# Queries and keys of a windowed attention stored as one 2 KB or 3 KB row for each partition and tile, with the stationary queries read at a stride of eight

## The chip, the cores and the metric

The kernel runs on one core of one Trainium2 chip. Its time is the device time of one execution in microseconds (us). The engines are TensorE (PE for its matmuls, PEld for its weight loads), VectorE (DVE), ScalarE (ACT), GpSimd (POOL) and SyncE (SP). Lower is better.

## The reference, cut to what matters

Three stages follow one another: attention over a causal window of 64 positions, a dense mixture of four experts, and a mixture of eight experts in which every token goes to one. Batch 2, 8 heads, 576 positions and 64 elements a head make N = 1152 tokens of D = 512 elements. Everything is float32.

```python
def _attn_ref(q, k, v):
    scores = scale * np.matmul(q, k.transpose(0, 1, 3, 2))
    rel = pos[:, None] - pos[None, :]
    mask = (rel >= 0) & (rel < window)
    scores = np.where(mask, scores, -1000000000.0)
    ...
    return np.matmul(attn, v).astype(np.float32)
```

The result, as 1152 rows of 512, goes through `out += p[:, e:e + 1] * (np.maximum(x @ w1[e], 0.0) @ w2[e])` for four experts, and then each row for which `x @ w_skip` is positive gets the gated product of its best one of eight experts added. The change touches only how `q` and `k` of the attention reach the chip and how they are read there.

## The kernel before, in words

**Tiles.** The tokens are cut into NT = 9 tiles of 128. A pair of heads fills the 128 partitions (64 elements each), so a tile has PAIRS = 4 pairs and the attention has 36 steps `p`, four for each tile. In a step TensorE makes the scores of one pair in two halves of 64 queries (L1068 to L1071): the stationary operand is `qz`, 128 columns, which hold the 64 queries of the first head and the 64 queries of the second; the moving operand is `kt`, 128 keys of the 192 that the tile can see. `qz` is zero where a head's columns meet the other head's partitions, so one matmul serves both heads. Each of these float32 matmuls shows as two MATMUL and two LDWEIGHTS records in the profile; a step has four of each, the attention 144.

**The layout.** `qz` (L215) is `[P, 3, PAIRS, HALVES, 2, WINDOW]`: three tiles in rotation, then pair, half, head, and the 64 queries next to one another. The host sends `q` as partition, tile, pair, query. `load_queries` (L318 to L321) brings one head's 64 partitions of a tile: on the SBUF side these are 8 pieces of 64 elements (256 bytes) with the other head's zeros between them. `kt` (L216) is `[P, 3, PAIRS, KEYS]`; `load_keys` (L347 to L357) brings 4 pieces of 192 elements (768 bytes) to each partition, from a `k` whose rows are all 1152 tokens. The zeros of `qz` are written once, for the first tile by VectorE (L1006, L1007), for the others by GpSimd (L456).

**Who issues the loads.** SyncE's queue issues nearly all of them in the written order of L369 to L384: keys and queries of tile 0, values of tile 0, queries and keys of tile 1, two pieces of the first weights, values of tile 1, two more pieces, and so on. One half of the queries of tile 0 is issued by ScalarE's queue. A tile's queries and keys count on one semaphore, `keys_landed`, for which TensorE waits at the first pair of the tile (L1060 to L1062).

**The order of the work.** TensorE starts with 9 filler matmuls (L1058, called as `fill(FILL_FIRST)`), which read no input. Then comes the prologue: 8 attention steps (two tiles) and the steps that finish them, one filler between any two. A step goes from TensorE (scores) to VectorE (mask and row minimum, L817), ScalarE (exponential, L626), VectorE (division, L827 to L829), TensorE (transpose, L1085), ScalarE (copy, L602), TensorE (product with the values, L1111) and ScalarE and VectorE (`xt_hi`, `xt_lo`). Between these steps ScalarE also rounds the first halves of four weight pieces (L602, `w_hi_a<-raw`), and GpSimd makes their low parts (L489). The dense product of expert 0 starts when those and `xt_hi` are there (L1181 to L1198). The other 28 attention steps are put between the matmuls of expert 0 (`beside_first`). After them nothing reads `qz` or `kt`.

**All later work** is the dense products (L1172), which split each float32 operand into a high and a low part and take three matmuls, the routing, and the products of the eight experts (L1261).

Of the kernel before, what the change touches and what calls it, by code (L numbers as in the profile page):

```python
# [13 lines left out]
P = 128  # L14
WINDOW = 64
# [4 lines left out]
def build_block(nc, q, k, v, dp, w1, w2, w_gate_skip, u1, u2, out):  # L20
# [4 lines left out]
    N, D = v.shape  # L25
    NT = N // P
    HD = 64
    HEADS = D // HD
    PAIRS = HEADS // 2
# [4 lines left out]
    HALVES = P // WINDOW  # L34
    KEYS = P + WINDOW
# [114 lines left out]
    with ExitStack() as ctx:  # L150
        def sb(name, shape, dt=F32, scope=ctx):
            return scope.enter_context(nc.sbuf_tensor(name, shape, dt))
# [59 lines left out]


        with ExitStack() as dense:
            qz = sb("qz", [P, 3, PAIRS, HALVES, 2, WINDOW], scope=dense)  # L215
            kt = sb("kt", [P, 3, PAIRS, KEYS], scope=dense)  # L216
            vt = sb("vt", [P, 2, HALVES, D], scope=dense)
            least = sb("least", [P, BUFFERS], scope=dense)
            sums = sb("sums", [P, BUFFERS], scope=dense)
            sb("unused_c", [P, 112], scope=dense)  # L220
            prob = sb("prob", [P, BUFFERS, P], scope=dense)
            prob_t = sb("prob_t", [P, 2, HALVES, P], scope=dense)
            xt_hi = sb("xt_hi", [P, KC, N], F32R, scope=dense)
            xt_lo = sb("xt_lo", [P, KC, N], F32R, scope=dense)
            ht_hi = sb("ht_hi", [P, FC, CN], F32R, scope=dense)
            ht_lo = sb("ht_lo", [P, FC, CN], F32R, scope=dense)
# [23 lines left out]
        zeroed, zeroed_more = sem("zeroed"), sem("zeroed_more")  # L250
# [66 lines left out]

        def load_queries(engine, t, j):  # L318
            own = slice(HD * j, HD * j + HD)
            engine.dma_start(qz[own, t % 3, :, :, j, :].rearrange("p a s n -> p (a s) n"),  # L320
                             q[own, t].rearrange("p a (s n) -> p (a s) n", s=HALVES)).then_inc(keys_landed[t % 3], 16)  # L321

        @block.sync
        def _(sp):
            def weights(matrix, e, before=None, pieces=range(KC), ring=raw, landed=raw_landed):


                for i in pieces:
                    if before is not None:

                        sp.wait_ge(before[0], before[1] * KC + (i + 1))
                    dst = ring[:, i, :]
                    if matrix is w1 or matrix is u1:
                        src = matrix[bass.ds(e, 1), P * i:P * i + P, :].rearrange("e p f -> p (e f)")
                    else:
                        dst = dst.rearrange("p (j d) -> p j d", j=2)
                        src = matrix[bass.ds(e, 1), 2 * P * i:2 * P * i + 2 * P, :].rearrange("e (j p) d -> p (e j) d", p=P)
                    sp.dma_start(dst, src).then_inc(landed[i], 16)

            def store(t):  # L340

                sp.wait_ge(y_added, NT * (E1 - 1) + t + 1)
                if t == NT - 1:
                    sp.wait_ge(last_x_half, 1)
                sp.dma_start(out[P * t:P * t + P, :], x[:, t, 0:D]).then_inc(out_stored, 16)

            def load_keys(t):  # L347

                if t >= 3:

                    sp.wait_ge(scores_ready, PAIRS * (t - 2))
                b, n0 = t % 3, P * t
                for j in range(2):
                    load_queries(sp, t, j)
                lo = max(0, n0 - WINDOW)
                sp.dma_start(kt[:, b, :, lo - (n0 - WINDOW):KEYS],
                             k[:, lo:n0 + P].rearrange("(a p) n -> p a n", p=P)).then_inc(keys_landed[b], 16)  # L357

            def load_values(t):

                if t >= 2:

                    sp.wait_ge(pv_done, PAIRS * (t - 1))
                for half in range(HALVES):
                    n0 = P * t + WINDOW * (half - 1)
                    lo = max(0, n0)
                    sp.dma_start(vt[lo - n0:P, t % 2, half, :], v[lo:n0 + P, :]).then_inc(values_landed[t % 2], 16)

            sp.dma_start(kt[:, 0, :, WINDOW:KEYS],  # L369
                         k[:, 0:P].rearrange("(a p) n -> p a n", p=P)).then_inc(keys_landed[0], 16)  # L370
            load_queries(sp, 0, 0)
            load_values(0)
            load_keys(1)
            weights(w1, 0, pieces=(0, 1))
            load_values(1)
            weights(w1, 0, pieces=(2, 3))
            load_keys(2)
            load_values(2)
            load_keys(3)
            weights(w2, 0, (w1_split, 0))  # L380
            load_values(3)
            for t in range(4, NT):
                load_keys(t)
                load_values(t)  # L384
            sp.dma_start(w_route[:], w_gate_skip).then_inc(wr_landed, 16)
            weights(w1, 1, (w2_split, 0))
            weights(w2, 1, (w1_split, 1))

            sp.wait_ge(xg_clear, 2)
            blank = x_sorted.rearrange("(p n) c -> p n c", p=P)  # L390
            for n0 in range(0, ROWS // P, BLANKS):
                n = min(BLANKS, ROWS // P - n0)
                sp.dma_start(blank[:, n0:n0 + n, :],
                             xg[:].unsqueeze(1).broadcast_to([P, n, D + 2])).then_inc(rows_blank, 16)
            with sp.Fori(2, E1) as e:
                weights(w1, e, (w2_split, e - 1))
                weights(w2, e, (w1_split, e))
            weights(u1, 1, (w2_split, E1 - 1))
            for t in range(CT):
                store(t)  # L400

            for i in range(KC):
                weights(u1, 0, (w1_split, E1), pieces=(i,))
                if i < CT:
                    store(CT + i)

            sp.wait_ge(h_ready, E1 * CHUNKS * FC + MORE_BLOCKS)
            weights(u2, 1, pieces=(0, 1), ring=raw_third, landed=third_landed)
            weights(u2, 0, (w1_split, E1 + 1), pieces=(0,))
            weights(u2, 1, pieces=(2, 3), ring=raw_third, landed=third_landed)  # L410
            weights(u2, 0, (w1_split, E1 + 1), pieces=(1,))
            store(2 * CT)
            weights(u2, 0, (w1_split, E1 + 1), pieces=(2,))
            store(2 * CT + 1)
            weights(u2, 0, (w1_split, E1 + 1), pieces=(3,))
            store(2 * CT + 2)
            weights(u1, 2, (w2_split, E1))

            sp.wait_ge(listed, 16 * NT)
            sp.wait_ge(out_stored, 16 * NT)  # L420
            sp.wait_ge(xs_ready, 1)
            weights(u2, 2, ring=raw_more, landed=more_landed)
            with sp.Fori(3, E2) as e:
                weights(u1, e, (w1_split, e + (E1 - 1)))
                weights(u2, e, (w2_split, e + (E1 - 1)), ring=raw_more, landed=more_landed)
# [3 lines left out]
        def _(pool):  # L429
# [8 lines left out]
            g = nc.gpsimd  # L438
# [14 lines left out]
            pool.wait_ge(masks_made, 2)  # L453
            for b in (1, 2):
                for j in range(2):
                    g.memset(qz[HD * j:HD * j + HD, b, :, :, 1 - j, :], 0.0).then_inc(zeroed_more, 1)  # L456
                    pool.wait_ge(zeroed_more, 2 * b - 1 + j)

            step(g.memset(xr[:, 1, :], 1.0))
# [320 lines left out]
        def _(dve):  # L780
            d = nc.vector
# [221 lines left out]


            d.memset(xr[:, 0, :], 0.0).then_inc(filler_made, 1)
            d.memset(qz[HD:P, 0, :, :, 0, :], 0.0).then_inc(zeroed, 1)  # L1006
            d.memset(qz[0:HD, 0, :, :, 1, :], 0.0).then_inc(zeroed, 1)  # L1007
            d.memset(kt[:, 0, :, 0:WINDOW], 0.0).then_inc(zeroed, 1)
            d.memset(vt[0:WINDOW, 0, 0, :], 0.0).then_inc(zeroed, 1)
            dve.wait_ge(masks_made, 1)  # L1010
# [40 lines left out]
        def _(pe):  # L1051
# [8 lines left out]
            def scores(p):  # L1060
                t, a = p // PAIRS, p % PAIRS
                if a == 0:  # L1062
                    pe.wait_ge(keys_landed[t % 3], 16 * 3 * (t // 3 + 1))
                if p == PAIRS:
                    pe.wait_ge(zeroed_more, 4)
                if p >= 2:

                    pe.wait_ge(scores_masked, 2 * p - 2)  # L1068
                for half in range(HALVES):
                    last = mm(ps_s[:, p % 2, P * half:P * half + P],  # L1070
                              qz[:, t % 3, a, half].rearrange("p j n -> p (j n)"),  # L1071
                              kt[:, t % 3, a, WINDOW * half:WINDOW * half + P], start=True, stop=True)
                last.then_inc(scores_ready, 1)
                if p == PROLOGUE - 1:
                    turn_probs(EARLY)
# [299 lines left out]
```

## Time and profile before

| | us |
|---|---|
| median of 3 runs | 633.48 |
| lowest and highest | 633.44, 634.48 |
| the profiled execution | 634.98 |
| its span, first to last instruction | 633.4 |
| TensorE busy in the span | 620.8 (98%) |
| weight loads busy | 552.8 (87%) |

The span is what the views of the trace cover; 1.6 us of the profiled execution lie around it. The mean granted clock is 0.995. A busy time of TensorE is the union of its matmul records, whose ends are modelled and overlap, so the distance from one start to the next says more than the length of one record.

### The profile page before, as it was taken

The numbers are of one execution on the slowest core, as the hardware profiler recorded it, in microseconds if no ns is written. First come the engines' busy times: TensorE is split into PE (matmuls) and PEld (weight loads), VectorE is DVE, ScalarE is ACT, GpSimd is POOL, SyncE is SP. The second block draws the span as 40 slices with busy tenths as digits, with TensorE's granted clock in tenths as the row PEclk, the third lists the DMA queues.
The fourth block names the chain that finished last, engine by engine and source line by source line (L and its number), as shares of the span: only waits on it lengthen the run. The fifth ranks groups of instructions, "written<-read, shape, count | busy, mean of one in ns | idle before, by whom it ended". The sixth has DMA issues, their size and how long they took to land.

```text
span 633.4 us, 9693 instructions
## 1 busy us (share of the span) xinstructions
PE 620.8 (98%) x3431; PEld 552.8 (87%) x3432; DVE 291.8 (46%) x760; ACT 245.5 (39%) x520; POOL 77.2 (12%) x121
## 2 busy tenths in 40 slices
PE   8999999999999999999999999999999999999995
PEld 7889999898989898989899998989878888888884
DVE  5576556524512124512124334344477744771681
ACT  5765546422402013301113221322345754773771
POOL 6660000000000000000000001000011321231231
PEclk9999999999999999999999999999999999999999
DMA  8744134006999994210002331033666858693551
GB/s 274 213 122 134 48 103 147 22 1 215 235 272 225 269 245 154 93 40 0 0 0 66 101 101 76 1 127 101 193 218 251 266 145 259 201 353 83 168 155 22
DMA packets 51314, 90.27 MB, mean 143 GB/s; under 512 B 13128, under 2 KB 17736, under 8 KB 51280
## 3 DMA queue, kind: packets, MB, share of 16 engines
q1 hardware_dynamic: 47088, 82.15, 43.6%
q0 software_dynamic: 3520, 7.53, 4.9%
q8 instruction: 20, 0.33, 0.2%
q10 hardware_dynamic: 672, 0.15, 0.1%
q14 instruction: 14, 0.11, 0.0%
HBM read 64.15 MB, written 27.08 MB: 144 GB/s over the span
## 4 chain that ended last, share of the span: by engine, by line
PE 95%; DVE 2%; ACT 1%; issue 1%; DMA 1%; POOL 0%; SPq 0%; POOLq 0%; DVEq 0%; ACTq 0%
PE ps_h L1172 31%; PE ps_y L1172 30%; PE ps_y L1261 10%; PE ps_h L1261 10%; PE ps_s L1070 2%; PE ps_o L1115 2%; PE ps_s L1276 2%; PE ps_s L1149 1%; PE ps_t L1085 1%; PE ps_h L1196 1%; PE ps_t L1250 1%; DMA qz<-q 1%; PE ps_t L1137 1%; ACT prob L626 0%; PE ps_h L1058 0%
## 5 line engine op out<-in xcount | busy, mean ns | idle before, releaser
L699 ACT ACTIVATE ht_hi<-ps_h 128x384 fp32r<-128x384 f32 (+1 forms) x104 | 48.5, 467 | 236.0 <-PE ps_h L1172 229.0
L1172 PE MATMUL ps_h<-xt_hi,w_hi_a 128*128 128x384 f32 (+1 forms) x400 | 131.0, 327 | 0.0
L1172 PE MATMUL ps_h<-xt_hi,w_lo_a 128*128 128x384 f32 (+1 forms) x400 | 129.4, 324 | 0.0
L1172 PE MATMUL ps_h<-xt_lo,w_hi_a 128*128 128x384 f32 (+1 forms) x400 | 129.4, 323 | 0.0
L1172 PE MATMUL ps_y<-w_hi_a,ht_hi 128*128 128x512 f32 x288 | 115.5, 401 | 0.0
L1172 PE MATMUL ps_y<-w_hi_a,ht_lo 128*128 128x512 f32 x288 | 112.7, 391 | 0.0
L1172 PE MATMUL ps_y<-w_lo_a,ht_hi 128*128 128x512 f32 x288 | 112.5, 391 | 0.0
L930 DVE SCALAR_TENSOR_TENSOR ht_lo<-ps_h,ht_hi 128x384 fp32r<-128x384 f32 (+1 forms) x104 | 54.7, 526 | 119.1 <-ACT ht_hi L699 118.9
L1172 PEld LDWEIGHTS ps_h<-xt_hi,w_hi_a 128*128 128x128 f32 x400 | 75.4, 188 | 0.5 <-DVE ht_lo L930 0.2
L1172 PEld LDWEIGHTS ps_h<-xt_lo,w_hi_a 128*128 128x128 f32 x400 | 75.4, 188 | 0.4
L1172 PEld LDWEIGHTS ps_h<-xt_hi,w_lo_a 128*128 128x128 f32 x400 | 75.3, 188 | 0.0
L1172 PEld LDWEIGHTS ps_y<-w_hi_a,ht_lo 128*128 128x128 f32 x288 | 54.1, 188 | 11.6
L1172 PEld LDWEIGHTS ps_y<-w_lo_a,ht_hi 128*128 128x128 f32 x288 | 54.2, 188 | 9.8
L1172 PEld LDWEIGHTS ps_y<-w_hi_a,ht_hi 128*128 128x128 f32 x288 | 54.2, 188 | 9.6
L494 POOL DMA_INDIRECT x_sorted<-x,dest x9 | 9.2, 1026 | 418.0 <-DVE dest L899 418.0
L795 DVE TENSOR_TENSOR w_lo_a<-raw,w_hi_a 128x1024 fp32r<-128x1024 f32 x44 | 52.8, 1222 | 14.6 <-ACT w_hi_a L602 14.5
L954 DVE SCALAR_TENSOR_TENSOR x<-ps_y,probs_e,x 128x512 f32<-128x512 f32 x26 | 19.5, 751 | 82.6 <-PE ps_y L1172 82.5
L602 ACT ACTIVATE w_hi_a<-raw 128x1024 fp32r<-128x1024 f32 (+1 forms) x56 | 53.8, 991 | 3.0 <-PE ps_y L1172 1.6
L626 ACT ACTIVATE prob<-prob,least 128x128 f32<-128x128 f32 x72 | 28.3, 394 | 32.2 <-DVE least L817 31.8
L795 DVE TENSOR_TENSOR hs_lo<-ps_s,hs_hi 128x512 fp32r<-128x512 f32 x24 | 16.5, 689 | 36.3 <-ACT hs_hi L602 36.3
L817 DVE CUSTOM_DVE_ANT_0 prob<-ps_s,mask 128x128 f32<-128x128 f32 x72 | 18.0, 287 | 16.1 <-PE ps_s L1070 15.8
L1070 PE MATMUL ps_s<-kt,qz 128*128 128x128 f32 x144 | 23.8, 290 | 0.6 <-DMA qz<-q 0.6
(176 smaller groups left out, 836.7 us busy)
## 6 DMA issues: line engine op xcount, KB each, us to landing
raw<-u SPq DMA_DIRECT2D x36, 512.0 KB, 4.4
x_sorted<-xg SPq DMA_DIRECT2D x4, 4112.0 KB, 43.1
raw<-w SPq DMA_DIRECT2D x32, 512.0 KB, 4.4
x<-u SPq DMA_DIRECT2D x24, 512.0 KB, 6.1
vt<-v SPq DMA_DIRECT2D x17, 256.0 KB, 2.9
xg<-x_sorted POOLq DMA_DIRECT2D x13, 257.0 KB, 5.6
kt<-k SPq DMA_DIRECT2D x8, 384.0 KB, 4.2
x_sorted<-xg SPq DMA_DIRECT2D x1, 2313.0 KB, 44.9
```

What stands on the lines that cost most here:

```text
L602: return a.activation(dst, src, ACT.Copy)
L626: a.activation(own, own, ACT.Exp, bias=least[:, u % BUFFERS:u % BUFFERS + 1], scale=-1.0, accum_out=sums[:, u % BUFFERS:u % BUFFERS + 1]). ...
L699: a.activation(ht_hi[:, pos, 0:P * tiles], ps_h[:, pos % 2, 0:P * tiles], ACT.Relu).then_inc(h_hi_done, 1)
L795: return d.tensor_tensor(dst, src, hi.bitcast(F32), ALU.subtract)
L817: d.tensor_tensor_reduce(out=prob[:, u % BUFFERS, :], in0=ps_s[:, p % 2, P * half:P * half + P], in1=mask[:, int(m), :], scale=SCALE, scal ...
L930: d.scalar_tensor_tensor(out=ht_lo[:, pos, 0:cn], in0=ps_h[:, pos % 2, 0:cn], scalar=0.0, in1=ht_hi[:, pos, 0:cn].bitcast(F32), op0=ALU.ma ...
L954: d.scalar_tensor_tensor(out=x[:, t, 0:D], in0=ps_y[:, t % 2, :], scalar=p_e, in1=x[:, t, 0:D], op0=ALU.mult, op1=ALU.add).then_inc(y_adde ...
L1070: last = mm(ps_s[:, p % 2, P * half:P * half + P], qz[:, t % 3, a, half].rearrange("p j n -> p (j n)"), kt[:, t % 3, a, WINDOW * half:WIND ...
L1115: last = mm(output_bank(r)[:, P * (2 * (r % 2) + half):P * (2 * (r % 2) + half) + P], vt[:, t % 2, half, P * a:P * a + P], prob_t[:, r % 2 ...
L1172: ins = mm(dst, hi_lo[l], rhs_hi_lo[r], start=(first and n == 0), stop=(last and n == 2))
L1261: ins = mm(dst, hi_lo[l][:, b, :], rhs_hi_lo[r][b], start=(first and n == 0), stop=(last and n == len(todo) - 1))
L1276: last = turn(ps_s[:, half, P * i:P * i + P], hs[:, P * f:P * f + P], ident[:])
```

## The change

`qz` becomes `[P, 3, 2, WINDOW, PAIRS, HALVES]`: head, query, pair, half. All of a partition's queries of a tile are then one run of 512 elements (2 KB), and the zeros beside it another. The host sends `q` in that order. The 128 stationary columns of a matmul, which lay next to one another, now lie 8 elements (32 bytes) apart. The host also sends `k` cut into tiles of 192 keys with their overlap, so that a partition's keys of a tile are one run of 768 elements (3 KB); only the first tile keeps four pieces of 512 bytes. Bytes, transfers, matmuls and waits keep their number and order.

```diff
-            qz = sb("qz", [P, 3, PAIRS, HALVES, 2, WINDOW], scope=dense)
+            qz = sb("qz", [P, 3, 2, WINDOW, PAIRS, HALVES], scope=dense)
...
         def load_queries(engine, t, j):
             own = slice(HD * j, HD * j + HD)
-            engine.dma_start(qz[own, t % 3, :, :, j, :].rearrange("p a s n -> p (a s) n"),
-                             q[own, t].rearrange("p a (s n) -> p (a s) n", s=HALVES)).then_inc(keys_landed[t % 3], 16)
+            engine.dma_start(qz[own, t % 3, j].rearrange("p n a s -> p (n a s)"),
+                             q[own, t].rearrange("p n a s -> p (n a s)")).then_inc(keys_landed[t % 3], 16)
...
-                b, n0 = t % 3, P * t
+                b = t % 3
                 for j in range(2):
                     load_queries(sp, t, j)
-                lo = max(0, n0 - WINDOW)
-                sp.dma_start(kt[:, b, :, lo - (n0 - WINDOW):KEYS],
-                             k[:, lo:n0 + P].rearrange("(a p) n -> p a n", p=P)).then_inc(keys_landed[b], 16)
+                sp.dma_start(kt[:, b].rearrange("p a n -> p (a n)"),
+                             k[:, t].rearrange("p a n -> p (a n)")).then_inc(keys_landed[b], 16)
...
-            sp.dma_start(kt[:, 0, :, WINDOW:KEYS],
-                         k[:, 0:P].rearrange("(a p) n -> p a n", p=P)).then_inc(keys_landed[0], 16)
+            sp.dma_start(kt[:, 0, :, WINDOW:KEYS], k[:, 0, :, WINDOW:KEYS]).then_inc(keys_landed[0], 16)
...
-                    g.memset(qz[HD * j:HD * j + HD, b, :, :, 1 - j, :], 0.0).then_inc(zeroed_more, 1)
+                    g.memset(qz[HD * j:HD * j + HD, b, 1 - j], 0.0).then_inc(zeroed_more, 1)
...
-            d.memset(qz[HD:P, 0, :, :, 0, :], 0.0).then_inc(zeroed, 1)
-            d.memset(qz[0:HD, 0, :, :, 1, :], 0.0).then_inc(zeroed, 1)
+            d.memset(qz[HD:P, 0, 0], 0.0).then_inc(zeroed, 1)
+            d.memset(qz[0:HD, 0, 1], 0.0).then_inc(zeroed, 1)
...
                     last = mm(ps_s[:, p % 2, P * half:P * half + P],
-                              qz[:, t % 3, a, half].rearrange("p j n -> p (j n)"),
+                              qz[:, t % 3, :, :, a, half].rearrange("p j n -> p (j n)"),
                               kt[:, t % 3, a, WINDOW * half:WINDOW * half + P], start=True, stop=True)
...
+    window = P // 2
+    columns = np.maximum(P * np.arange(N // P)[:, None] + np.arange(-window, P)[None, :], 0)
+    k_tiles = k.transpose(1, 3, 0, 2).reshape(H * HD // P, P, N)[:, :, columns].transpose(1, 2, 0, 3)
     arrays = {
-        "q": q.transpose(1, 3, 0, 2).reshape(H * HD // P, P, N // P, P).transpose(1, 2, 0, 3),
-        "k": k.transpose(1, 3, 0, 2).reshape(H * HD, N),
+        "q": q.transpose(1, 3, 0, 2).reshape(H * HD // P, P, N // P, P // window, window).transpose(1, 2, 4, 0, 3),
+        "k": k_tiles,
```

## Rows read from the trace of the kernel before

**Rows 1.** The page: busy time of TensorE, and all DMA packets by size.
```profile
PE 620.8 (98%) x3431; PEld 552.8 (87%) x3432; DVE 291.8 (46%) x760; ACT 245.5 (39%) x520; POOL 77.2 (12%) x121
DMA packets 51314, 90.27 MB, mean 143 GB/s; under 512 B 13128, under 2 KB 17736, under 8 KB 51280
```

**Rows 2.** Stages: busy us (count) of each engine, granted clock, DMA share, GB/s.
```profile
0.00:6.00 6.00, 4.21 (x18) 3.93 (x19) 1.91 (x6) 1.30 (x2) 4.13 (x16) 1.00 0.64 163
6.00:22.50 16.50, 15.49 (x136) 12.81 (x136) 10.41 (x59) 12.17 (x47) 9.70 (x23) 1.00 0.94 300
22.50:60.00 37.50, 36.05 (x257) 33.18 (x257) 25.39 (x107) 24.14 (x79) 16.73 (x24) 1.00 0.48 143
60.00:120.00 60.00, 59.75 (x434) 55.71 (x433) 36.75 (x175) 31.66 (x118) 0.00 (x0) 1.00 0.29 92
```

**Rows 3.** The chain of waits, 0 to 50 us: start, length, what.
```profile
1.48 4.46 DMA qz<-q
...
6.07 1.19 PE ps_s L1070 x4
...
7.69 0.87 PE ps_s L1070 x4
8.58 0.29 DVE prob L817
...
22.56 0.39 ACT xt_hi L602
```

**Rows 4.** Timeline of TensorE's matmuls: start, length, first to last of a run.
```profile
1.30 4.21 PE L1058 MATMUL ps_h<-xr 128*128 128x128 f32 x18 [1.30 <-DVE xr L1005]
6.07 1.19 PE L1070 MATMUL ps_s<-kt,qz 128*128 128x128 f32 x4 [0.56 <-DMA qz<-q]
```

**Rows 5.** DMA issues on the page: size, median us from issue to landing.
```profile
kt<-k SPq DMA_DIRECT2D x1, 256.0 KB, 3.1
```

**Rows 6.** Timeline of SyncE's queue, 0 to 6 us: start, time to issue.
```profile
1.48 0.72 SPq L320 DMA_DIRECT2D qz<-q  x1
2.25 1.24 SPq L367 DMA_DIRECT2D vt<-v  x2
3.53 1.29 SPq L320 DMA_DIRECT2D qz<-q  x2
...
5.53 1.08 SPq L338 DMA_DIRECT2D raw<-w  x2
```

**Rows 7.** The DMA view of 3.5 to 4.85 us (first) and 9.5 to 10.9 us.
```profile
q1 hardware_dynamic: 561, 0.23, 77.4%
...
q1 hardware_dynamic: 186, 0.53, 100.0%
```

**Rows 8.** The DMA view of 5.5 to 5.9 us: the first weight piece's landing.
```profile
raw<-w SPq DMA_DIRECT2D x1, 512.0 KB, 6.4
```

**Rows 9.** Timelines of ScalarE (first) and GpSimd, 0 to 24 us.
```profile
7.76 0.40 ACT L626 ACTIVATE prob<-prob,least 128x128 f32<-128x128 f32 x1 [4.05 <-DVE least L817]
...
12.47 0.61 ACT L602 ACTIVATE w_hi_a<-raw 128x512 fp32r<-128x512 f32 x1
...
18.40 2.96 POOL L489 TENSOR_TENSOR w_lo_a<-raw,w_hi_a 128x256 fp32r<-128x256 f32 x4 [1.69 <-ACT w_hi_a L602]
```

**Rows 10.** Weight loads grouped by line and shape: count, busy us, mean ns.
```profile
L1070 PEld LDWEIGHTS ps_s<-kt,qz 128*128 128x128 f32 x144 | 21.5, 202 | 2.4 <-issue 0.8
L1115 PEld LDWEIGHTS ps_o<-prob_t,vt 128*128 128x128 f32 x112 | 14.8, 191 | 2.1 <-issue 2.0
L1276 PEld LDWEIGHTS ps_s<-ident,hs 128*128 128x128 f32 x96 | 11.9, 141 | 3.2 <-ACT hs L707 0.2
...
L1111 PEld LDWEIGHTS ps_o<-prob_t,vt 128*64 128x64 f32 x32 | 1.3, 136 | 0.7 <-issue 0.7
```

**Rows 11.** Timeline of the weight loads, in the prologue and in the dense stage.
```profile
7.27 0.97 PEld L1070 LDWEIGHTS ps_s<-kt,qz 128*128 128x128 f32 x4
...
27.79 0.54 PEld L1070 LDWEIGHTS ps_s<-kt,qz 128*128 128x128 f32 x4
```

## The prediction

> **What bounds the kernel now.** The first thing to read is the busy time: TensorE is busy for 620.8 of 633.4 us [rows 1]. So the time changes where TensorE gets more or less to do, or where it waits. The next view is the one by stages. The attention, the only part touched, lies in the first 120 us, and in its last 60 us TensorE is busy for 59.75 us at a granted clock of 1.00 [rows 2]. Transfers there take a DMA share of 0.29: whatever queries and keys cost after the first 22.5 us is hidden, and only what TensorE does itself counts. In the prologue, 6 to 22.5 us, the DMA share is 0.94 at 300 GB/s, so transfers are worth looking at [rows 2].
>
> The chain of waits then tells what sets the start. It goes through a load of queries: issued at 1.48 us, 4.46 us to its landing, then the first scores at 6.07 us [rows 3]. The timeline shows how long TensorE stood still for that: its fillers run from 1.30 for 4.21 us, to 5.51, and the next matmul comes 0.56 us later, released by that load [rows 4]. From 6.07 to 8.58 the chain is on TensorE, then it passes through VectorE and ScalarE, and it ends in `xt_hi` at 22.56, after which the dense matmuls begin [rows 3]. ScalarE, the busiest helper, starts its first exponential at 7.76 and is busy for 12.17 of the 16.5 us [rows 2, 9]. A chain of dependent steps with no slack behind a load moves as a whole with that load.
>
> **The transfers.** The queries move in 18 loads of 64 partitions, 8 pieces of 256 bytes each: 9216 of the 13128 packets under 512 bytes [rows 1]. They become 18 x 64 = 1152 packets of 2 KB; the eight later key loads go from 512 packets of 768 bytes to 128 of 3 KB. The price of a packet comes from two stretches. One has 561 packets of 410 bytes on average in 77.4% of 16 engines for 1.35 us: 16.7 us, 30 ns each. The other has 186 of 2850 bytes in 100% of 16 engines for 1.4 us: 22.4 us, 120 ns each [rows 7]. A line through both gives 15 ns for a packet and 0.037 ns for a byte; so 24 ns at 256 bytes, 43 at 768, 91 at 2 KB, 129 at 3 KB (estimates). A load of queries costs 512 x 24 / 16 = 0.77 us before and 64 x 91 / 16 = 0.36 after; a load of keys 1.38 and 1.03. Issuing it took SyncE 0.72 us in the first case; a load of values with plain rows takes 1.24 / 2 = 0.62 at the same place [rows 6], so 0 to 0.1 us may be saved, and I take 0.
>
> Tile 0 needs two such loads, which share the 16 engines: 0.8 us less before the later one lands. It landed at 1.48 + 4.46 = 5.94; it will land at about 5.1. The keys of tile 0, whose packets do not change, land after 3.1 us, before that [rows 5]. Even if the estimate is off by half, the queries land by 5.55, about when the fillers end at 5.51, so TensorE stands still for 0.56 us less and no more: the fillers are next in its queue and cannot be shortened. Bounds: 0, if packets of queries were not what delayed the load, and 0.77 us, if the next matmul starts one filler spacing (4.21 / 18 = 0.23 us) after the last filler's start rather than at its modelled end. I take 0.6, near the idle time itself.
>
> **Does the rest of the prologue follow?** Its other input is the first weights, and the first piece is the closest: issued at 5.53, landed after 6.4 us at 11.9, used by ScalarE at 12.47 [rows 6, 8, 9]. Ahead of it in the queue stand four query loads and one key load, which give back 4 x 0.41 + 0.35 = 2.0 us of DMA time, so it comes earlier by more than its user. The low parts on GpSimd end at 18.40 + 2.96 = 21.36, 1.2 us before `xt_hi` [rows 3, 9], and they hang on ScalarE, which moves too. So 0.6 us survives to the dense stage. Waits for mask and zeros are unchanged: the same bytes are set by the same instructions, in one run instead of pieces, at 0 (gain or loss of 0.1 us behind the 4.2 us of fillers). Copies on the later queue: 0, hidden by the dense stage at a DMA share of 0.48 and 0.29 [rows 2]; they would only count if that cover went.
>
> **The stationary read.** All 144 weight loads of the scores now fetch each element 32 bytes after the last. Nothing in this trace reads a stationary operand in that way, so the price has to be bounded. First, is a load hidden? 64 columns take 136 ns and 128 take 191 [rows 10]: 55 ns for 64 columns, so 110 ns of each 128-column load are the fetch. Four loads take 0.54 us in the dense stage, 0.12 us from one to the next [rows 11]: the fetch fills its slot, and a longer one lies openly on TensorE's path. Second, can it be longer? Against it: the loads for transposes, also 128 columns of float32, take 141 ns [rows 10], 50 ns less for the same bytes. So the memory can hand out an element twice as fast as a plain float32 load takes it, and even if each distant element cost two of those beats, the plain load would not notice. The early loads agree: 0.97 us for four at 7.27 against 0.54 later [rows 11], so the load's pace is that of the array's side, not of the memory. Lower bound 0 (a shorter load would be no gain, because four matmuls of 128 columns fill the same slots), upper bound a fetch of twice the length. I take 0, by the transposes, the nearest row that shows the reading side alone.
>
> **Sum.** Transfers -0.6, stationary read 0, all else 0: the profiled execution of 634.98 would become 634.4. It is 1.5 us above the median of 633.48, so for the median the sum is 632.9. A measurement of this kernel can tell 0.2%, 1.3 us, from no change; this is no change.
>
> **Rival A, slower: the fetch takes twice as long.** Each of the 144 loads then takes 110 ns more. In the dense stage there are 28 x 4 = 112 of them. The first of every four can be fetched under the longer matmul before it, so between 3 and 4 of each four count: 28 x 3.5 x 0.11 = 10.8 us (9.2 to 12.3). Of the 32 in the prologue, 12 run at half pace anyway and part of the rest waits for ScalarE: 0 to 3.5, I take 1.8. With the 0.6 gained: +12.0, 645.5 us (641.5 to 648). It decides from the point where the fetch of a strided column passes 0.86 ns (55 / 64); every further 0.1 ns costs 144 x 128 x 0.1 = 1.8 us. For it speaks that the slots are full, against it the transposes. The Trainium skill ("Advanced Engine Details and Errata", SBUF Cachelines) has a rule that speaks for it: the on-chip memory has lines of 16 bytes, at least two hits on a line are needed to absorb the access latency, and an access pattern that takes another line each time is slowed. Read literally, this puts the result at rival A's time; read as two beats for a line, it agrees with the transposes.
>
> **Rival B, faster: the matmuls of the scores reach their full pace earlier.** In the prologue four score matmuls take 0.87 us on the chain at 7.69 [rows 3], 0.22 us each, against 0.12 in the dense stage [rows 11], though the view by stages grants 1.00, the 2.4 GHz level, in both [rows 2]. TensorE had been busy for 4.21 us, idle for 0.56 and busy again. Without the pause the fast pace may come at once. Then the 2.5 us of the chain from 6.07 to 8.58 shrink to 1.3, and with the 0.6 before, 1.8 us go: 631.7 us. Against it: from 1.30 to 5.51 there was no pause and the pace was slow too. The Trainium skill ("TensorE: Matmul & The Clock Gate", What's actually happening) says that the throttled state is the default and that activity releases it, which would allow this.
>
> **Rival C: nothing changes at the start.** The wait was for latency and not for packets, and the median stays at 633.5. It counts as no change too.
>
> **How the numbers follow.** Forecast 0.50 (632.9), rival A or a smaller part of it 0.30, rival B 0.14, rival C 0.06. Faster by over 0.2%: rival B and a little of the forecast's upper gains, 0.15. Within 0.2%: 0.55. Slower: 0.30. The likeliest case's own range is 632.5 to 633.6. The range over cases has to reach into rival A, since leaving it out would leave 3 in 10; it goes from rival B with its margin, 631.3, to 647.0, which leaves out only the top of A and what is beyond B.
>
> **What would show it.** Right: the idle time before the first scores, released by the load of queries, is gone or below 0.1 us; first scores at about 5.4; `xt_hi` near 22.0; loads of `qz` still 0.12 us apart with a mean near 202 ns; packets under 512 bytes down by about 9200. Rival A: four loads of `qz` in the dense stage take about 0.98 us instead of 0.54, and every attention step is longer by 0.4 us to the same matmuls. Rival B: four score matmuls before 8 us in about 0.45 us. The prediction is wrong if strided loads lengthen at all, or if the weights' landing rather than `xt_hi` releases the dense stage.

## The result and the profile after

The changed kernel takes 644.09 us (median of 5 runs, 643.97 to 645.53) against 633.48; the ratio is 1.0167, 95% interval 1.0153 to 1.0181. The forecast of 632.9 with no difference was wrong, and rival A, 645.5, was the case that came. The profiled execution took 644.06 us with a span of 642.5.

The page of the changed kernel and its view by stages (columns as in [rows 1, 2]):

```profile
PE 631.9 (98%) x3431; PEld 566.1 (88%) x3432; DVE 293.0 (46%) x760; ACT 246.3 (38%) x520; POOL 77.7 (12%) x121
DMA packets 40178, 90.27 MB, mean 141 GB/s; under 512 B 3912, under 2 KB 4424, under 8 KB 40144
...
22.50:60.00 37.50, 36.94 (x242) 35.11 (x241) 23.42 (x101) 22.61 (x72) 16.81 (x24) 1.00 0.41 126
60.00:120.00 60.00, 60.00 (x399) 57.43 (x399) 32.89 (x149) 27.62 (x105) 0.00 (x0) 1.00 0.31 97
```

TensorE is busy for 11.1 us more, with the same number of instructions. The packets under 512 bytes fell from 13128 to 3912, exactly the 9216 of the queries. The granted clock is 1.00 in these stages and in the two of the prologue, as before: the lost time is not a lower clock. Between 22.5 and 120 us TensorE gets through 641 matmul records where it was 691 [rows 2].

The two profiled executions differ by 9.1 us and the medians by 10.6. The 1.5 us between these lie in the trace of before, far behind the attention, where the granted clock was low for some 3 us:

```profile
474.00:476.00 2.00, 2.00 (x11) 2.00 (x11) 1.60 (x10) 0.00 (x0) 0.33 (x1) 0.52 0.45 176
```

From the last product of the attention to its end that execution took 510.3 us, the changed kernel's 508.7, and those of the six runs below that are compared in time took 508.6 to 509.1.

The weight loads by line and shape, which answer to [rows 10]; the last row is of the kernel before:

```profile
L1068 PEld LDWEIGHTS ps_s<-kt,qz 128*128 128x128 f32 x144 | 37.1, 329 | 1.3 <-issue 0.4
L1113 PEld LDWEIGHTS ps_o<-prob_t,vt 128*128 128x128 f32 x112 | 14.8, 191 | 0.3 <-issue 0.2
L1083 PEld LDWEIGHTS ps_t<-ident,prob 128*128 128x128 f32 x72 | 12.3, 188 | 1.1 <-DVE prob L827 0.6 <-issue 0.3
L1274 PEld LDWEIGHTS ps_s<-ident,hs 128*128 128x128 f32 x96 | 11.9, 140 | 3.2 <-ACT hs L705 0.2
...
L1085 PEld LDWEIGHTS ps_t<-ident,prob 128*128 128x128 f32 x72 | 8.8, 142 | 2.3 <-DVE prob L829 1.1 <-DVE prob L835 0.4 <-issue 0.3
```

The loads of `qz` take 329 ns instead of 202 on average (the median went from 192 to 335; the average before holds the slow early loads too). The loads of the transposes (`ps_t`) went from 142 to 188 on average: the first of the two that stand right behind the strided loads became longer, up to 272 ns, while the median stayed at 143. Loads of the same shape that follow no strided load stayed at 191 and 140. The timelines of the loads and of the matmuls (first lines of each) and the chain of waits show what that does to a step:

```profile
5.58 1.03 PEld L1068 LDWEIGHTS ps_s<-kt,qz 128*128 128x128 f32 x4 [0.36 <-issue]
...
25.37 1.03 PEld L1068 LDWEIGHTS ps_s<-kt,qz 128*128 128x128 f32 x4
```

```profile
1.30 4.21 PE L1056 MATMUL ps_h<-xr 128*128 128x128 f32 x18 [1.30 <-DVE xr L1003]
5.61 1.19 PE L1068 MATMUL ps_s<-kt,qz 128*128 128x128 f32 x4
6.63 0.39 PE L1056 MATMUL ps_h<-xr 128*128 128x128 f32 x2
```

```profile
7.02 0.95 PE ps_s L1068 x4
...
23.45 0.39 ACT xt_hi L600
23.98 1.67 PE ps_h L1194 x12
25.65 0.94 PE ps_s L1068 x4
...
43.96 0.83 PE ps_s L1068 x4
```

Four loads take 1.03 us instead of 0.54, so (1.03 - 0.335) / 3 = 0.23 us from one to the next instead of (0.54 - 0.192) / 3 = 0.12, in the prologue as in the dense stage. On the chain a step's scores take 0.94 us after matmuls of 256 columns and 0.83 after those of 512, under which the first load is fetched in part; it was 0.45 in both places. The pause before the first scores is gone: they start at 5.61, 0.46 us earlier than in [rows 4], with no idle time in front. By 23.45 that lead has become a lag of 0.89 us at `xt_hi` [rows 3].

**Where the 10.6 us are.** The dense stage starts 0.89 us later (23.98 against 23.09), and the last matmul of the attention with the values comes at 133.77 against 123.12, 10.65 us later. So the 28 steps inside the dense stage cost 9.76 us, 0.35 us each. That is less than what the scores of a step became longer: 12 steps by 0.49 and 16 by 0.38 us on the chain, 12.0 us together. Pauses of TensorE elsewhere in the stretch went from 1.14 us to none, which explains a part; some 1.1 us of the difference is not placed.

### The profile page after: what moved, and what is told of

It is laid out like the page before. It is cut to its first block, busy times and chain, and to the rows that moved or that the text cites. A ratio compares the mean times of both kernels' runs of the same rounds, so it can differ in the third digit from the quotient of the medians.

```text
span 642.5 us, 9693 instructions
## 1 busy us (share of the span) xinstructions
PE 631.9 (98%) x3431; PEld 566.1 (88%) x3432; DVE 293.0 (46%) x760; ACT 246.3 (38%) x520; POOL 77.7 (12%) x121
## 2 busy tenths in 40 slices
DMA packets 40178, 90.27 MB, mean 141 GB/s; under 512 B 3912, under 2 KB 4424, under 8 KB 40144
## 4 chain that ended last, share of the span: by engine, by line
PE 97%; DVE 1%; issue 0%; ACT 0%; POOL 0%; POOLq 0%; ACTq 0%
PE ps_h L1170 30%; PE ps_y L1170 30%; PE ps_y L1259 10%; PE ps_h L1259 10%; PE ps_s L1068 5%; PE ps_o L1113 2%; PE ps_s L1274 2%; PE ps_t L1083 1%; PE ps_s L1147 1%; PE ps_h L1056 1%; PE ps_h L1194 1%; PE ps_t L1248 1%; PE ps_t L1135 1%; POOL out L512 0%; PE ps_y L1109 0%
## 5 line engine op out<-in xcount | busy, mean ns | idle before, releaser
L1068 PE MATMUL ps_s<-kt,qz 128*128 128x128 f32 x144 | 38.6, 390 | 0.1
L1068 PEld LDWEIGHTS ps_s<-kt,qz 128*128 128x128 f32 x144 | 37.1, 329 | 1.3 <-issue 0.4
```

The costliest lines, as they stand in the source:

```text
L1068: last = mm(ps_s[:, p % 2, P * half:P * half + P], qz[:, t % 3, :, :, a, half].rearrange("p j n -> p (j n)"), kt[:, t % 3, a, WINDOW * hal ...
```

## The experiments

Each ratio is against the kernel before on the same chip.

**Another stride and another size of piece.** The first run puts the stationary columns 16 bytes apart, the second 8:

```diff
-            qz = sb("qz", [P, 3, 2, WINDOW, PAIRS, HALVES], scope=dense)
+            qz = sb("qz", [P, 3, HALVES, 2, WINDOW, PAIRS], scope=dense)
...
-                              qz[:, t % 3, :, :, a, half].rearrange("p j n -> p (j n)"),
+                              qz[:, t % 3, half, :, :, a].rearrange("p j n -> p (j n)"),
```

> The changed kernel with half, head, query, pair as the order of qz: the stationary columns are 4 elements (16 bytes) apart, the queries arrive in 2 pieces of 1 KB for each partition. Theory A (the fetch of a weight load is slowed when every element lies in another 16-byte line; The Trainium skill, Advanced Engine Details and Errata, SBUF Cachelines, would have it so): loads of qz stay at 335 ns and 0.23 us apart, 644 us as with a stride of eight. Theory B (the cost grows with the distance in bytes): about half of the 143 ns more, 0.17 us apart, 637 to 640 us. Theory C (the time is lost to the transfers or their timing and not to the stride): the time depends on the size of the pieces, 643 to 645 us, but with loads back at 192 ns.

```diff
-            qz = sb("qz", [P, 3, 2, WINDOW, PAIRS, HALVES], scope=dense)
+            qz = sb("qz", [P, 3, PAIRS, 2, WINDOW, HALVES], scope=dense)
...
-                              qz[:, t % 3, :, :, a, half].rearrange("p j n -> p (j n)"),
+                              qz[:, t % 3, a, :, :, half].rearrange("p j n -> p (j n)"),
```

> The changed kernel with pair, head, query, half as the order of qz: columns 2 elements (8 bytes) apart, the queries in 4 pieces of 512 bytes for each partition, the keys in rows of 3 KB. Theory A: two elements share a line, the loads are back at 192 ns and 0.12 us apart; 0.5 us or so of the pause before the first scores is kept, so 632.9 us (632.3 to 633.5), or 631.5 if the full pace of the score matmuls comes early and counts. Theory B: a quarter of the cost, 636 us. Theory C: 643 us or more.

Measured: 644.11 us at a stride of four (ratio 1.0154, 1.0135 to 1.0174) and 633.29 at two (0.9992, 0.998 to 1.0004). The queries' loads, minimum, median and maximum in ns, first at four and then at two:

```profile
L1068 PEld LDWEIGHTS ps_s<-kt,qz x144: 307/329/337, 6.3 to 127.4; 128*128 128x128 f32 x144
```

```profile
L1068 PEld LDWEIGHTS ps_s<-kt,qz x144: 193/196/198, 6.1 to 115.8; 128*128 128x128 f32 x144
```

A stride of four costs the same as one of eight, a stride of two nothing, though both carry the 3 KB rows of keys. Theory B (in step with the distance) and theory C (the transfers) fall; theory A stands, the cost is there when every element lies in another 16 bytes. The run with a stride of two shows one thing more: it kept its pause before the first scores (0.86 us, scores at 6.18), and its dense stage still began at 22.38, 0.71 us earlier than before. This bears on the start, below.

**The keys alone.** `k` is laid out as in the changed kernel, `q` and `qz` as before.

> The kernel before with the changed keys alone (rows of 3 KB from the second tile on), queries as before. All theories: loads of qz at 192 ns. The keys of the first tile and both its query loads are unchanged, so the pause of 0.56 us before the first scores stays and the time is 633.5 us. If the transfers behind the first tile mattered it would be below 632.9.

Measured: 633.68 us, ratio 0.9995 (0.998 to 1.0009). The keys' rows are worth nothing that shows. Its timelines of TensorE and ScalarE:

```profile
6.41 0.68 PE L1068 MATMUL ps_s<-kt,qz 128*128 128x128 f32 x4 [0.90 <-DMA qz<-q]
...
12.87 0.63 ACT L600 ACTIVATE w_hi_a<-raw 128x512 fp32r<-128x512 f32 x1 [0.84 <-DMA raw<-w]
```

The pause is there, even longer. But the four score matmuls take 0.68 us where they took 1.19 [rows 4]: the full pace had come early in this execution. And the dense stage starts at 23.19, against 23.09 before. This bears on rival B, below.

**A table of strides.** Groups of 8 matmuls ahead of the kernel before, on zeros, and otherwise the same kernel (707.38 us in one run, 767.53 for the second table):

```diff
+            def every(src, s, n=P):
+                return src[:, 0:n * s].rearrange("p (n s) -> p n s", s=s)[:, :, 0]
...
+            for _ in range(8):
+                mm(ps_h[:, 0, 0:8], every(flat, 8), flat[:, 0:8], start=True, stop=True)
```

> The kernel before with groups of 8 matmuls ahead of it whose weight loads fetch 128 columns at strides of 1, 2, 3, 4, 5, 6, 8, 16 and 32 elements (moving operand of 8 columns, so that the load sets the pace), the same for the fp32r type at 1, 4, 5 and 8, then a moving operand of 512 columns at strides of 1, 2, 4, 5 and 8, then transposes at 1, 2, 4 and 8. Some 30 us longer than before. Theory A: loads 0.11 to 0.12 us apart at 1 and 2, between at 3 (four elements on three lines), 0.23 from 4 on and no more at 16 and 32. Theory B: rises from 1 to 32 in step with the stride. If the memory side sets it, the transposes (0.11 us at a stride of one) show the same 0.23 us at 4 and 8, because each line then costs about 1.8 ns whatever the load does with it; if the array side sets it they stay shorter.

The timeline of the loads at strides 2, 4 and 32 (16 records each), and the view by stages over strides 1 and 2, over 3, and over 4 to 32:

```profile
23.58 1.97 PEld L1322 LDWEIGHTS ps_h<-w_hi_a 128*128 128x128 f32 x16
...
28.41 3.83 PEld L1326 LDWEIGHTS ps_h<-w_hi_a 128*128 128x128 f32 x16
...
46.50 3.56 PEld L1336 LDWEIGHTS ps_h<-w_hi_a 128*128 128x128 f32 x16
```

```profile
22.00:25.40 3.40, 3.40 (x33) 3.40 (x31) 0.00 (x0) 0.00 (x0) 0.00 (x0) 1.00 0.00 0
25.40:28.40 3.00, 3.00 (x19) 3.00 (x18) 0.00 (x0) 0.00 (x0) 0.00 (x0) 0.83 0.00 0
28.40:50.00 21.60, 21.60 (x98) 21.60 (x98) 0.00 (x0) 0.00 (x0) 0.00 (x0) 0.50 0.00 1
```

The spacing rises from 0.12 us to 0.23 and then stays, but the granted clock falls to 0.50 (its 1.2 GHz level) on the way, while TensorE did nothing but loads and matmuls of 8 columns from 21.90 us on, at strides of 1 and 2 first and then of 3. The two causes are mixed from the stride of four on, so the table alone settles nothing; it was run again with 30 matmuls of 512 columns ahead of each short group.

> As the first table, but every group is short and follows 30 matmuls of 512 columns, so that the granted clock stays at 1.00 (in the first table it fell to 0.50 from the stride of 4 on, which mixes two causes). Plain float32 loads at strides 1, 2, 3, 4, 8, 32; fp32r loads at 1, 2, 4, 8; transposes at 1, 4, 8; then a moving operand of 512 columns at 1, 2, 4, 8. Line theory: plain loads 0.11, 0.12, 0.19, 0.23, 0.23, 0.22 us apart; fp32r loads the same 0.11, 0.12, 0.23, 0.23; transposes 0.11 to 0.12 at all strides, each read in half the time of a plain load, so the limit would not be the memory alone. Clock theory (the 0.23 us came with the lower clock): all near 0.11 at a granted clock of 1.00, which the 0.23 us in the changed kernel at 1.00 speaks against. Moving operand: if it is fetched like a load, 512 columns take 0.9 us at 4 and 8 against 0.22 at 1.

The granted clock was 1.00 in all stretches up to 150 us. The timeline of the matmuls: plain float32 at strides 1, 2, 3, 4, 8, 32 (8 records each); fp32r at 1, 2, 4, 8 (4 each); transposes at 1, 4, 8 (8 each); a moving operand of 512 columns at 1, 2, 4, 8 (8 each).

```profile
24.04 0.95 PE L1325 MATMUL ps_h<-w_hi_a 128*128 128x8 f32 x8
31.80 0.99 PE L1328 MATMUL ps_h<-w_hi_a 128*128 128x8 f32 x8
39.56 1.39 PE L1331 MATMUL ps_h<-w_hi_a 128*128 128x8 f32 x8
47.72 1.80 PE L1334 MATMUL ps_h<-w_hi_a 128*128 128x8 f32 x8
56.32 1.84 PE L1337 MATMUL ps_h<-w_hi_a 128*128 128x8 f32 x8
64.95 1.69 PE L1340 MATMUL ps_h<-w_hi_a 128*128 128x8 f32 x8
73.38 0.50 PE L1343 MATMUL ps_h<-w_hi_a 128*128 128x8 f32 x4
80.69 0.52 PE L1346 MATMUL ps_h<-w_hi_a 128*128 128x8 f32 x4
87.99 0.87 PE L1349 MATMUL ps_h<-w_hi_a 128*128 128x8 f32 x4
95.62 0.89 PE L1352 MATMUL ps_h<-w_hi_a 128*128 128x8 f32 x4
103.27 1.04 PE L1355 MATMUL ps_h<-ident,w_hi_a 128*128 128x128 f32 x8
110.96 1.12 PE L1358 MATMUL ps_h<-ident,w_hi_a 128*128 128x128 f32 x8
118.76 1.05 PE L1361 MATMUL ps_h<-ident,w_hi_a 128*128 128x128 f32 x8
126.48 1.98 PE L1364 MATMUL ps_h<-w_hi_a 128*128 128x512 f32 x8
128.29 3.78 PE L1366 MATMUL ps_h<-w_hi_a 128*128 128x512 f32 x8
131.89 3.87 PE L1368 MATMUL ps_h<-w_hi_a 128*128 128x512 f32 x8
135.58 3.63 PE L1370 MATMUL ps_h<-w_hi_a 128*128 128x512 f32 x8
```

The last record of a short group lasts 0.26 us, so plain loads come every (0.95 - 0.26) / 7 = 0.10 us at 1, 0.10 at 2, 0.16 at 3, 0.22 at 4 and 8, 0.20 at 32. The fp32r loads go from 0.08 to 0.20 at the same place. The clock theory falls and the line theory holds for plain loads. Transposes, with the same stationary shape, keep their 0.11 to 0.12 us at a stride of eight. But that is the distance of their matmuls of 128 columns, and it hides that their loads did become longer:

```profile
L1355 PEld LDWEIGHTS ps_h<-ident,w_hi_a 128*128 128x128 f32 x8 | 0.9, 140 | 0.1
L1361 PEld LDWEIGHTS ps_h<-ident,w_hi_a 128*128 128x128 f32 x8 | 1.0, 192 | 0.1
```

They take 140 ns at a stride of one, 208 at four and 192 at eight; in the first table it was 208 (the median) at two already. And the moving operand, which neither theory had right, is slower already at a stride of two: 0.45 us (from 128.29 to 131.89 for 8) against 0.23 for 512 columns, and no slower at eight.

**The same rows without the stride.** A partition's row is ordered head, pair, half, query, so each head's 64 queries are a run, but the two heads' runs lie apart. With one matmul for each head the stationary columns are next to one another:

```diff
+                    for j in range(2):
+                        own = slice(HD * j, HD * j + HD)
+                        last = mm(ps_s[own, p % 2, P * half:P * half + P], qz[own, t % 3, j, a, half, :],
+                                  kt[own, t % 3, a, WINDOW * half:WINDOW * half + P], start=True, stop=True)
```

> The transfers of the changed kernel (rows of 2 and 3 KB) with columns next to one another: a partition's row is head, pair, half, query, and each head gets a matmul of its own, 64 stationary columns and 64 contraction rows in its own quarter of the array, in place of one of 128 by 128 (8 score matmuls and loads in a step's two halves where 4 are now; the zeros of qz are not read). If the two heads' matmuls run side by side, a step takes about 0.45 us as before the change, and the time is 632.9 us with the pause before the first scores gone; if they run one after the other a step takes 0.85 us and the time is about 644 us like the changed kernel. In both cases the loads are short, which keeps the line theory; and the pause ahead of the first scores (0.56 us before, none in the changed kernel) is gone if rows of 2 KB are what ended it.

Measured: 638.78 us, ratio 1.0077 (1.0059 to 1.0095), between the two cases. The timelines of matmuls and loads and the chain of waits:

```profile
5.53 0.65 PE L1070 MATMUL ps_s<-kt,qz 64*64 64x128 f32 x8
...
89.11 0.65 PE L1070 MATMUL ps_s<-kt,qz 64*64 64x128 f32 x8
89.70 0.44 PE L1084 MATMUL ps_t<-ident,prob 128*128 128x128 f32 x2
```

```profile
27.00 0.41 PEld L1070 LDWEIGHTS ps_s<-kt,qz 64*64 64x64 f32 x8
```

```profile
21.76 1.66 PE ps_h L1195 x12
23.41 0.58 PE ps_s L1070 x8
```

The loads are short (0.41 us for eight) and the two heads' matmuls do run side by side: eight records in 0.58 us, where 0.85 was expected for one after the other. In the trace the two of a pair start 7 ns apart and the pairs 0.11 us. Each change between quarters and the whole array costs some more: 0.31 us from the last dense matmul at 88.80 to the scores, which was 0.23 before, and 0.27 us for the two transposes behind them instead of 0.22. A step ends up 0.22 us longer than with the keys alone ((127.86 - 21.76) - (123.24 - 23.19), over 28). The start is as fast as hoped: no pause, and the dense stage begins at 21.76.

**Rows from the host, zeros and all.** `q` is sent with the zeros of `qz` in it, so that a load is one run of 4 KB for each partition in the old order; the memsets go.

> The kernel before with the zeros of qz sent by the host: the old order, columns next to one another, one run of 4 KB for each partition in a load, twice the bytes, and no memsets of qz on VectorE and GpSimd. Loads of qz at 192 ns. By the packet estimates a query load takes 64 x 166 / 16 = 0.66 us of the engines against 0.77 before, so the first queries land within 0.3 us of before and the time stays within 0.5 us of it: 633.2. If only the number of packets mattered, the pause would vanish.

Measured: 633.8 us, ratio 1.0 (0.9988 to 1.0012). The pause grew:

```profile
7.11 1.20 PE L1061 MATMUL ps_s<-kt,qz 128*128 128x128 f32 x4 [1.60 <-DMA qz<-q]
```

The load of SyncE's queue landed 5.49 us after its issue at 1.49, 1 us later than before. Twice the bytes in an eighth of the packets are slower, so it is not the number of packets alone. The dense stage began at 24.53 and the last product of the attention with the values at 124.54, 1.44 and 1.42 us later than before.

**The best of both.** Only the first two tiles, whose queries everything waits for, get rows of 2 KB (into a still unused part of `x`) and a matmul for each head; tiles 2 to 8 are as before, with the keys in rows.

```diff
+            if t < 2:
+                engine.dma_start(x[own, NT - 2 + t, 0:D],
+                                 q[own, t].rearrange("p a n -> p (a n)")).then_inc(keys_landed[t % 3], 16)
+                return
```

> The kernel before with the changed keys, and with the queries of tiles 0 and 1 alone in rows of 2 KB with columns next to one another (in a part of x that is still free) and a matmul for each head, as in the run with two quadrants; tiles 2 to 8 as before, loads at a stride of one. If rows of 2 KB end the pause and the prologue follows, the first scores start near 5.5 us, the dense matmuls near 21.8 (21.76 in the run with two quadrants, 23.09 before), the dense steps take 0.45 us as before, and the median is 1.3 us below before, 632.1: a ratio of 0.998 that the comparison may just fail to tell from 1. If the start of the prologue does not count, 633.5.

Measured: 632.69 us, ratio 0.9991 (0.9979 to 1.0003): 0.5 us below the 633.17 of before in the same comparison, and not to be told from it. Timeline and chain:

```profile
5.46 1.12 PE L1075 MATMUL ps_s<-kt,x 64*64 64x128 f32 x8
```

```profile
22.36 1.66 PE ps_h L1204 x12
24.02 0.45 PE ps_s L1078 x4
```

The pause is gone, the dense stage starts 0.73 us earlier than before instead of the expected 1.3, and the dense steps keep their 0.45 us. In this execution the first step was still at the slow pace (1.12 us for eight records, 0.65 in the next).

## Why the prediction was wrong

**What bounds the kernel: right.** TensorE's own work counted, and the start of the dense stage with it. From that start to the last product of the attention it is 100.0 us before, with the keys alone, with 4 KB rows and with the first tiles in rows, so a later start is passed on in full (24.53 and 124.54 with 4 KB rows). In the kernels with short loads that start moved by 1.4 us at most either way (21.76 with two quadrants), which is little beside the 9.76 us of the strided steps and hardly to be told in medians.

**The stationary read: the step that failed.** The prediction saw that the loads fill their slots and that a longer fetch would lie openly on the path; both held. Then it took the upper end away by the transposes: "the memory can hand out an element twice as fast as a plain float32 load takes it, and even if each distant element cost two of those beats, the plain load would not notice". The first half holds for distant elements too, in the sense that transposes at a stride of eight still come every 0.11 us; but their loads pay for the distance as well, 192 to 208 ns instead of 140, hidden under their matmuls. The second half does not follow: a plain load of the same elements goes from 0.10 to 0.22 us. What one kind of load can do was no bound for another kind. The second argument, that the early loads run at the pace of the array's side, was true of loads at a stride of one and silent on distant elements. The value should have been the upper end.

The Trainium skill ("Advanced Engine Details and Errata", SBUF Cachelines) has the rule of 16-byte lines that need at least two hits. For plain weight loads the runs agree in place and kind: nothing lost at a stride of two, half of the extra at three, all of it at four, no more at 32. Two other readers do not follow it: the loads for transposes and the moving operand lose at a stride of two already, where two elements share a line. The prediction named the page and then weighed a row about another kind of load more heavily.

**Rival A's price: right in its build.** Per load 0.23 - 0.12 = 0.11 us more, as priced. The dense steps cost 9.76 us against 10.8 (9.2 to 12.3), because pauses between steps took up a part; the prologue, all told, 0.89 against 1.8 - 0.6 = 1.2. Sum 10.65 against 12.0. Its range of 641.5 to 648 is a little off its own bounds, which add up to 642.1 and 648.7. That a strided load costs next to nothing while the pace is slow is borne out at a stride of four, where two early steps of scores took 0.91 and 0.90 us on the chain against 0.87 before.

**The transfers: right at 2 KB, by a wrong scale.** The pause of 0.56 us is gone with 2 KB rows in three kernels (changed, two quadrants, first tiles in rows), where the later load landed 4.0, 3.9 and 3.8 us after its issue instead of 4.46: in the changed kernel at 5.47, where the prediction had 5.1. But the line through two packet prices said that 512 bytes and 1 KB would already help, and there the load took 4.56 and 4.75 us; with the old 256 bytes and the keys alone it took 4.80. So the same packets scatter by 0.34 us between two executions, and only the 2 KB rows lie outside that scatter, 0.5 to 1.0 us below. Why only at 2 KB stays open; these are single profiled executions. Another term was put at 0 and was not: SyncE issued such a load in 0.55 us instead of 0.72, and the first weights went out 0.41 us earlier.

**Rival B: the mechanism came, the price was wrong.** The full pace arrived early in the changed kernel (two filler records in 0.39 us at 6.63), but also with the keys alone and with a stride of two, whose pauses were 0.90 and 0.86 us. So it is not the closed pause that brings it, and it differs between executions of like kernels. It is worth less than 1.2 us: with the keys alone the scores began 0.34 us later than before and the dense stage 0.10 later, so 0.24 us came back; with a stride of two 0.11 later and 0.71 earlier, so 0.82 us. One difference between the two is in the traces: with the keys alone ScalarE stood still for 0.84 us until the first weights had landed (12.87), with a stride of two it rounded them at 11.72. That this is the whole difference is not shown.

**Rival C** did not come: the start did move. **The rest of the prologue: not shown to follow.** The prediction let the whole 0.6 us survive to the dense stage. The last run, without a pause, began its dense stage at 22.36; the run with a stride of two, with a pause of 0.86 us, at 22.38. So the earlier start of 0.73 us in the last run cannot be put down to the closed pause, and none of it can be told from noise in the medians.

## What to carry to other kernels

Before a tile is laid out for the sake of its transfer, ask how TensorE reads it. Plain float32 weight loads with elements 16 bytes or more apart came every 0.22 us instead of every 0.10 to 0.12, which is open time wherever loads follow one another as fast as they can (short moving operands); up to 8 bytes apart they cost nothing. A transfer that is hidden is no reason for a new layout, and the few loads that are waited for at the start can be treated by themselves.

## What the runs showed of the hardware

- Plain loads of 128 columns at a granted clock of 1.00: 0.10 us at strides of 1 and 2, 0.16 at 3, 0.20 to 0.22 from 4 to 32.
- The distance hardly depends on the clock when the load is strided: at a granted clock of 0.50 (first table) it was 0.23 us at a stride of 4, while fp32r loads at a stride of 1 came every 0.21 us there instead of every 0.08.
- Transposes come every 0.11, 0.12 and 0.11 us at strides of 1, 4 and 8, but their loads take 140, 208 and 192 ns, and 208 at a stride of 2 (first table).
- A moving fp32r operand of 512 columns takes 0.23 us at a stride of 1 and 0.45, 0.46 and 0.43 at 2, 4 and 8. In the first table the stride of 1, at a clock of 0.50, took 0.45 too. Both are 512 elements at about 1.1 in a ns, so a strided moving operand loses what the higher clock would give. No line of 16 bytes explains this, nor the longer loads of transposes, since two of their elements share one at a stride of two; the cause was not looked for.
- In a stretch of loads with matmuls of 8 columns, at strides of 1, 2 and 3, the granted clock went from 1.00 to 0.50 (first table); with strided loads among dense matmuls it did not (1.00 in the changed kernel).
- Two matmuls of 64 by 64 in opposite quarters of the array overlap: 8 records in 0.58 us; one after the other at the 0.11 us of a single one they would take 0.9 (an estimate).
